# Banded attention with 8 instead of 32 global key columns: 232 keys a tile

## The diff under test

The banded path now keeps 8 global columns, so that the window has 104 keys and a tile 232. Window and own keys of a pair of heads stand side by side in one buffer of 256 columns, of which the first 24 are unused; a key load thus writes four runs of 128 columns in each partition. A run-time `n_global` over 8 takes the general path.

```diff
-GLOB, PREV = 32, 96
-KEYS = GLOB + PREV + P
+GLOB, PREV = 8, 96
+WIN = GLOB + PREV
+KEYS = WIN + P
...
-        kW = sb("kW", [P, RING, 2, PAIRS, P], where=am)
+        kW = sb("kW", [P, RING, PAIRS, 2 * P], where=am)
...
-        SC = lambda f, e: ps[:, 2 * f + e, :].rearrange("p (j k) -> p j k", k=KEYS)
+        SC = lambda f, e: ps[:, 2 * f + e, 0:2 * KEYS].rearrange("p (j k) -> p j k", k=KEYS)
...
-                sp.dma_start(kW[:, t % RING, 1, :, :], A_k[:, t, :, :]).then_inc(k_in[t % RING], 16)
+                sp.dma_start(kW[:, t % RING, :, P:2 * P], A_k[:, t, :, :]).then_inc(k_in[t % RING], 16)
...
-                    sp.dma_start(v_win[GLOB:P, slot, :], A_v[GLOB:P, t - 1, :]).then_inc(v_in[slot], 16)
+                    sp.dma_start(v_win[GLOB:WIN, slot, :], A_v[P - PREV:P, t - 1, :]).then_inc(v_in[slot], 16)
...
-                    pool.tensor_copy(kW[:, slot, 0, :, GLOB:P], kW[:, before, 1, :, GLOB:P]).then_inc(k_window, 1)
-                    pool.tensor_copy(kW[:, slot, 0, :, 0:GLOB], kW[:, before, 0, :, 0:GLOB]).then_inc(k_window, 1)
+                    pool.tensor_copy(kW[:, slot, :, P - PREV:P], kW[:, before, :, 2 * P - PREV:2 * P]).then_inc(k_window, 1)
+                    pool.tensor_copy(kW[:, slot, :, P - WIN:P - PREV], kW[:, before, :, P - WIN:P - PREV]).then_inc(k_window, 1)
...
-                        keys = kW[rows, slot, 1, pair, :] if first_of_batch(t) else kW[rows, slot, :, pair, :]
-                        last = pe.matmul(SC(f, i % 2)[:, i // 2, P if first_of_batch(t) else 0:KEYS], q_rows[rows, slot, pair, :], keys,
+                        keys = kW[rows, slot, pair, P if first_of_batch(t) else P - WIN:2 * P]
+                        last = pe.matmul(SC(f, i % 2)[:, i // 2, WIN if first_of_batch(t) else 0:KEYS], q_rows[rows, slot, pair, :], keys,
...
-                        last = pe.transpose(PT(t, j)[:, (2 * i + c) * P:(2 * i + c + 1) * P],
-                                            prob[:, t % 2, 2 * j + i, c * P:(c + 1) * P], ident[:, :])
+                        keys = slice(WIN, KEYS) if c else slice(0, WIN)
+                        last = pe.transpose(PT(t, j)[0:keys.stop - keys.start, (2 * i + c) * P:(2 * i + c + 1) * P],
+                                            prob[:, t % 2, 2 * j + i, keys], ident[:, :])
...
-                        v = (v_win, v_own)[c]
+                        v, keys = (v_win, v_own)[c], (WIN, P)[c]
...
-                            last = pe.matmul(PO[e * D:(e + 1) * D, j, :], v[:, slot, cols], probT[:, j // 2, j % 2 * 2 + e, c, :],
+                            last = pe.matmul(PO[e * D:(e + 1) * D, j, :], v[0:keys, slot, cols], probT[0:keys, j // 2, j % 2 * 2 + e, c, :],
...
-                part = prob[:, t % 2, i, P if first_of_batch(t) else 0:KEYS]
+                part = prob[:, t % 2, i, WIN if first_of_batch(t) else 0:KEYS]
...
-                cols = slice(P if first_of_batch(t) else 0, KEYS)
+                cols = slice(WIN if first_of_batch(t) else 0, KEYS)
```

More of the change, by code:

```diff
@@ L124, in program @@
         inv_rows = sb("inv_rows", [P, 2, SQUARE], where=am)
-        wval = prob[:, 1, :, :].rearrange("p i k -> p (i k)").rearrange("p (t c) -> p t c", t=CT)
+        wval = prob[:, :, :, :].rearrange("p s i k -> p (s i k)")[:, 2 * H * KEYS - CT * C:2 * H * KEYS].rearrange("p (t c) -> p t c", t=CT)
         rel = probT[:, 0, 0:2, :, :].rearrange("p a b c -> p (a b c)")[:, 0:KEYS]
@@ L253, in invT_of @@
         def invT_of(t):
-            return kW[:, 0, t % 2, :, :] if t >= LATE_INVERSES else invT[:, t % 2, :, :]
+            return kW[:, 0, 2 * (t % 2):2 * (t % 2) + 2, :].rearrange("p a (b k) -> p (a b) k", b=2) if t >= LATE_INVERSES else invT[:, t % 2, :, :]
         def first_of_batch(t):
@@ L382, in key_window @@
                 if first_of_batch(t):
-                    pool.tensor_copy(kW[:, slot, 0, :, 0:GLOB], kW[:, slot, 1, :, 0:GLOB]).then_inc(k_window, 1)
+                    pool.tensor_copy(kW[:, slot, :, P - WIN:P - PREV], kW[:, slot, :, P:P + GLOB]).then_inc(k_window, 1)
                 else:
@@ L412, in _ @@
             with pool.If(banded(pool)):
-                pool.iota(rel, pattern=[[-1, KEYS]], base=P, channel_multiplier=1,
+                pool.iota(rel, pattern=[[-1, KEYS]], base=WIN, channel_multiplier=1,
                           allow_small_or_imprecise_dtypes=True).then_inc(iotas, 1)
@@ L1054, in _ @@
                 dve.wait_ge(iotas, 2)
-                own, window_keys = slice(GLOB + PREV, KEYS), slice(GLOB, KEYS)
+                own, window_keys = slice(WIN, KEYS), slice(GLOB, KEYS)
                 link(dve.tensor_scalar(lt, rel, n_local, None, ALU.is_lt))
```

## What the kernel has to compute

```python
# q, k, v: batch 2, 8 heads, 768 positions, 64 per head; n_global = 8, n_local = 96
rel = pos[:, None] - pos[None, :]
is_global = pos[None, :] < n_global
is_local = (rel >= 0) & (rel < n_local)
keep = is_global | is_local
scores = scale * q @ k.T - slopes * where(is_global & ~is_local, n_local, abs(rel))
a = exp(where(keep, scores, -1e9) - max)
x = (a / (sum(a) + 1e-9)) @ v                # to (2, 768, 512)
x = (sigmoid(conv5(x)) * (x @ w_val)) @ w_out
h = relu(x @ w_in)                           # 1024 wide
return (h * sigmoid(conv3(h))) @ w_out2
```

## The kernel as it stood

| what | value |
|---|---|
| time, median of 3 runs | 270.22 us (269.54 to 270.37) |
| the profiled execution | 269.72 us, its span 267.9 us |
| busy, share of the span | TensorE 97%, VectorE 71%, ScalarE 57%, GpSimd 18% |
| the chain that ended last, by engine | TensorE 85%, VectorE 6%, DMA 4%, ScalarE 3% |
| 34 to 60 us, busy | TensorE 25.44, VectorE 23.23, ScalarE 21.37 us of 26 |
| 60 to 75 us, busy | TensorE 14.87, VectorE 13.50, ScalarE 14.30 us of 15 |
| 75 to 90 us, busy | TensorE 14.69, VectorE 14.09, ScalarE 13.60 us of 15 |
| key load, from issue to landing | median 5.2 us, 12 loads of 256 KB |
| granted TensorE clock | 1.00 throughout |

### One profiled run, no edit

The page is one execution under the profiler, slowest core; times in us unless marked ns, Lnnn a source line. Parts: engine busy times, 40 slices in busy tenths (PEclk is TensorE's granted clock), DMA queues, the critical chain, the costliest instruction groups (busy, mean ns, idle before and its releaser), DMA issues.

```text
span 267.9 us, 4415 instructions
## 1 busy us (share of the span) xinstructions
PE 261.0 (97%) x1526; PEld 205.9 (77%) x1526; DVE 190.0 (71%) x467; ACT 151.6 (57%) x346; POOL 47.4 (18%) x70
## 2 busy tenths in 40 slices
PE   8899999999999989999999999999999999999995
PEld 7444558788778878888888888888888888888883
DVE  0388479999889977998950897988409998991000
ACT  1051569889998767343554407965537649753100
POOL 1012056695387621200000000000000000000000
PEclk9999999999999999999999999999999999999999
DMA  6999807686897111000000000000000003004021
GB/s 199 355 377 315 289 7 208 203 259 191 240 262 232 45 43 42 4 1 0 2 0 0 0 2 0 1 0 0 2 0 0 0 2 132 24 0 159 0 100 57
DMA packets 20263, 25.16 MB, mean 94 GB/s; under 512 B 3728, under 2 KB 10384, under 8 KB 20112
## 3 DMA queue, kind: packets, MB, share of 16 engines
q1 hardware_dynamic: 19088, 23.86, 27.9%
q10 hardware_dynamic: 1152, 1.01, 1.1%
HBM read 21.52 MB, written 3.34 MB: 93 GB/s over the span
## 4 chain that ended last, share of the span: by engine, by line
PE 85%; DVE 6%; DMA 4%; ACT 3%; issue 1%; ACTq 1%
PE ps L559 21%; PE ps L561 20%; PE ps L560 20%; PE ps L455 8%; PE ps L530 6%; PE ps L515 5%; PE ps L502 5%; DMA win<-in_win 4%; DVE prob L949 2%; ACT prob L699 1%; DVE probT L956 1%; DVE total_eps L960 1%; DVE g L977 1%; DVE xT L972 0%; ACT probT L706 0%
## 5 line engine op out<-in xcount | busy, mean ns | idle before, releaser
L699 ACT ACTIVATE prob<-prob,low 128x256 f32<-128x256 f32 (+1 forms) x96 | 45.9, 482 | 6.6 <-DVE low L949 6.4
L977 DVE SCALAR_TENSOR_TENSOR g<-xT,cw,g 128x512 f32<-128x512 f32 x48 | 34.3, 779 | 1.6 <-ACT g L734 1.6
L805 ACT ACTIVATE h<-ps 128x512 f32<-128x512 f32 x24 | 14.0, 595 | 31.2 <-PE ps L561 31.2
L949 DVE CUSTOM_DVE_ANT_0 prob<-ps,bias 128x256 f32<-128x256 f32 x80 | 30.4, 408 | 1.7 <-PE ps L502 1.7
L455 PE MATMUL ps<-win,w1t 128*128 128x512 f32 x56 | 24.7, 596 | 1.0 <-DMA win<-in_win 1.0
L559 PE MATMUL ps<-gh,Wh 128*128 128x512 f32 x64 | 24.9, 389 | 0.0
L561 PE MATMUL ps<-gh,Wl 128*128 128x512 f32 x64 | 24.9, 389 | 0.0
L561 PE MATMUL ps<-hghA,w2l 128*128 128x512 f32 x64 | 24.9, 389 | 0.0
L560 PE MATMUL ps<-hglA,w2h 128*128 128x512 f32 x64 | 24.9, 389 | 0.0
L559 PE MATMUL ps<-hghA,w2h 128*128 128x512 f32 x64 | 24.9, 389 | 0.0
L560 PE MATMUL ps<-gl,Wh 128*128 128x512 f32 x64 | 24.9, 389 | 0.0
(11 more groups left out here) (101 smaller groups left out, 527.7 us busy)
## 6 DMA issues: line engine op xcount, KB each, us to landing
q_rows<-in_q SPq DMA_DIRECT2D x12, 256.0 KB, 4.8
kW<-in_k SPq DMA_DIRECT2D x12, 256.0 KB, 5.2
v_own<-in_v SPq DMA_DIRECT2D x12, 256.0 KB, 3.3
invT<-inv_turned SPq DMA_DIRECT2D x20, 128.0 KB, 3.4
out<-xT SPq DMA_DIRECT2D x5, 512.0 KB, 2.8
w<-in_w SPq DMA_DIRECT2D x8, 256.0 KB, 11.0
v_win<-in_v SPq DMA_DIRECT2D x10, 192.0 KB, 3.3
prob<-in_wval SPq DMA_DIRECT2D x1, 1024.0 KB, 9.6
```

The source lines that it names most:

```text
L699: act.activation(part, part, ACT.Exp, scale=-1.0, bias=low[:, t % 2, i:i + 1], accum_out=total[:, t % 2, i:i + 1]).then_inc(exp_done, 1)
L805: act.activation(h_cols(m, c), pieces(HB(m), c), ACT.Relu).then_inc(relu_done, 1)
L949: dve.tensor_tensor_reduce(prob[:, t % 2, i, cols], SC(f, e)[:, i % HH // 2, cols], table, -SCALE, 3.0e38, ALU.add, ALU.min, low[:, t % 2, ...
L977: dve.scalar_tensor_tensor(out=pieces(g[:, m, :], c), in0=x_cols(m, c, tap - PAD1), scalar=cw1[:, m, tap:tap + 1], in1=pieces(g[:, m, :], ...
```

## On the chip

Faster: a run takes 0.56% less time than it did.

| | before | after |
|---|---|---|
| time, median of 21 runs | 269.99 us (268.37 to 271.64) | 268.07 us (266.98 to 270.46) |
| ratio to before | | 0.9944, 95% interval 0.9927 to 0.9962 |
| span of the profiled execution | 267.9 us | 268.7 us |
| VectorE, ScalarE busy over the span | 190.0, 151.6 us | 188.6, 150.1 us |

What follows compares the result with a forecast made beforehand. The prediction took TensorE's direct hand-over (40 to 70 us), then ScalarE and VectorE (70 to 93 us), as limits; savings of 0.8 and 0.7 us, together 1.5 us, took 270.2 us to 268.7 us, range 267.4 to 270.2 us.

Steps and rivals of the forecast that it cites:

- the sum: Whole kernel: 0.8 us plus 0.7 us saved in the attention, together 1.5 us, taking 270.2 us to 268.7 us.
- The prices of the steps: Attention tiles with a previous tile: 24 fewer columns save 0.16 us a tile on TensorE, 0.20 on VectorE, 0.16 on ScalarE.
- the turns get nothing: Turns of the probabilities in each tile: they still give 128 columns each, so no saving was counted.
- the stages could be summed: Attention, 40 to 93 us: two limits follow one another, so their savings of 0.8 and 0.7 us add to 1.5 us.
- five tiles in which TensorE hands on to itself: 40 to 70 us: scores, turns and value product follow without a gap; 0.16 us saved a tile, 0.8 us in all.
- four where VectorE and ScalarE set the pace: 70 to 93 us: both over 90% busy; about four tiles save 0.16 to 0.20 us each, 0.7 us in all.
- The way to the other side: Key loads in 512 B pieces take up to twice 5.2 us, first value product 2 to 3 us late: 271.5 us; thought unlikely.
- The arrival in full at the end: From 97 us to the end TensorE works almost without a gap, so an earlier start there should arrive in full.

## Review

### Why the prediction was right

**The main cause.** Each of the ten tiles with a window handles 232 key columns instead of 256, and the three engines that hand a tile on each save about the same on it: TensorE 0.16 us (scores 1.93 to 1.77 us), VectorE 0.20 us (8 scores, 408 to 383 ns each), ScalarE 0.16 us (8 exponentials, 501 to 481 ns). That it is the columns is shown: with the new key buffer and still 256 columns the time was that of before (269.63 us, ratio 1.0012), and with 200 columns, for a band of 64 instead of 96 keys, it fell further, to 265.34 us. The stretch from the first scores to the first matmul of the layer behind the attention fell from 70.82 to 69.82 us in the mean of the profiles, all behind it stayed at 170.6 us, and the time fell by 1.5 us (ratio 0.9944, 0.9927 to 0.9962). 268.7 us was forecast, 268.07 measured; 0.2 us of that difference is the kernel before, which came to 269.99 us and not to the 270.2 that the sum started from.

**The prices of the steps held.** They were worked out from the instructions of the first tile of a batch, which have 128 columns in the same kernel: 0.16, 0.20 and 0.16 us a tile forecast, and just that measured.

**That the turns get nothing was nearly right.** They got 0.01 to 0.02 us a tile, since the probabilities are their stationary operand: a load of 128, 104 and 72 columns took 141, 129 and 114 ns. The Trainium skill, TensorE: Matmul & The Clock Gate, section LDWEIGHTS (loading the stationary operand), says that such a load goes by its columns and not by its rows. The trace agrees with the rule, not with its size: from 128 to 72 columns it is 0.48 ns a column where the page's 1/1.2 ns would be 0.83. It agrees on the rows too: the value product loads 64 columns of v in 135 ns with 104 rows and in 136 with 128. Its matmuls move 128 queries either way and stay at 281 ns.

**That the stages could be summed was too simple.** The forecast gave 0.8 us to five tiles in which TensorE hands on to itself and 0.7 us to four where VectorE and ScalarE set the pace. Up to the scores of the eighth tile, which takes in four of the five, the profiles show 0.3 us and not 0.64; behind them they show 0.7 us, where the fifth and the four others should have given 0.86. The first loss has a cause that the forecast left out, GpSimd. VectorE's `total_eps` is an operation on the sums of the exponentials, 0.17 us long by itself. It did not end before the operation that GpSimd had under way (1.27 us, whatever the number of columns), and a tile came late once it took more than about 0.8 us. With 232 columns it took 1.12 to 1.28 us in each of the five profiles, in one of them twice, and each time cost the tile 0.30 to 0.46 us; with 256 columns, in the four profiles of the same cut, it took at most 0.92 us in these tiles and cost 0.13 us. The rows show whose end VectorE waited for; that the shorter tile makes the two meet for longer is read from them, and no run moved GpSimd's work. With only TensorE's matmuls narrowed the time was 269.15 us (ratio 0.9980, 0.9948 to 1.0012), with only VectorE's and ScalarE's work narrowed 269.35 us (0.9981, 0.9961 to 1.0001); with both, 0.9944. These intervals are too wide to say whether the gain needs all three engines.

**That the sum met the measured 1.5 us is in part luck.** Its two terms were 0.8 and 0.7 us; the stretch that they describe gave 1.0 us in all, and the other 0.5 us of the time was not found in it.

**The way to the other side did not open.** Slower key loads were the danger named: 512 B pieces, landing in up to twice the 5.2 us. With the new layout and the old 256 columns a key load landed in 5.4 us, and the time was that of before (1.0012, 0.9993 to 1.0032).

**The arrival in full at the end was right**, and is the firmest thing here: from the first val matmul to the end it was 170.5 to 170.7 us in every profile, whatever the start and the columns.

**What stays open.** The stretch explains 1.0 of the 1.5 us. A second, small place is the bias tables: where VectorE set the start, it took 17.12 and 17.27 us with 256 columns and 16.97 to 17.09 us with 232 from the first use of n to the first scores, so 0.1 to 0.2 us, and only then. The remainder lies within the error of both numbers (1.0 to 2.0 us for the time; stretches scatter by 1 us between executions of one kernel), and was not settled. Two kernels with the load of n held back to the last place, so that VectorE set the start of both, stood 1.34 us apart by their medians and 1.0 us by their ratios to before.

### What to carry to other kernels

- Price a narrower tile from instructions of another width in the same trace, and multiply by the tiles; do it for every engine of the hand-over, not just for the one that the chain names. Then look for the waits just off the chain that do not shrink, as here VectorE's for GpSimd's 1.27 us operation: one of 0.92 us in before had 0.1 us too many already, and each tile made shorter can lengthen it. With 56 columns fewer, where all three saved 0.37 us a tile or more, the stretch fell by 3.9 us in its one profile.
- Don't take the instruction that comes first to mind for what another waited on. `total_eps` reads the sums of the exponentials, yet all of these had ended before it began; the end that it shared each time was GpSimd's.
- When a gain is smaller than the scatter of the start, one profile misleads: after's profiled execution was longer than before's. Cut each trace at the same matmuls and compare the stretch that the change touches.

### What the runs showed of the hardware

- A short operation of VectorE (`total_eps`, 8 columns, 0.17 us) lasts until the operation that GpSimd has under way ends: 91 of 168 took over 0.2 us, up to 1.28 us, and all 91 ended at most 0.06 us behind one of GpSimd's. The profile counts VectorE as busy meanwhile, so no idle time points to it.
- The start of this kernel scatters by 3 us between executions, and three things make it. One is the landing of a 2 KB load queued behind 256 KB ones on the same queue (in use from 7.8 to 11.5 us, the same kernel lines); where VectorE began after about 9 us, the first scores followed 16.7 to 17.5 us behind it. Issued one place earlier it was in use at 6.3 us, and the median did not move.
- The second is the landing of a part of w_in: in one execution with n in use at 6.3 us TensorE waited for it until 10.2 us, and the first scores began at 27.64 us instead of 25.42.
- The third is TensorE's first 16 weight-product matmuls: the same block took 3.83 us in one execution and 6.12 us in another, in which TensorE had to wait 0.6 us for its first weights. There a weight load takes 337 ns in the median instead of 190:

```profile
L471 PEld LDWEIGHTS ps<-win,w1t x16: 190/337/338, 5.1 to 10.6; 128*128 128x128 f32 x16
L471 PE MATMUL ps<-win,w1t x16: 379/634/796, 5.1 to 10.8; 128*128 128x256 f32 x16
```

  The granted clock of the profile reads 1.00 in that stretch, so these rows don't show why.
- A stop of TensorE of 4.9 us later on did show in the granted clock (0.50 from 29 to 35 us, 0.75 in the mean of 10 us), and the next weight product took 8.76 us instead of 7.08.
